# Attention and two expert layers on one core: the first ranked weight matrix loaded behind the eight gate-side matrices

### What is the reference?

```python
x = attention(q, k, v)                     # 8 x 8 heads x 576 x 64 -> 4608 x 512
# first expert layer: soft slots
c = softmax(x @ phi, rows); d = softmax(x @ phi, columns)
slot_out[e] = relu((d.T @ x)[e] @ w1[e]) @ w2[e]        # 8 experts, 4 slots each
x = c @ slot_out                                        # rank 32
# second expert layer: each token to its best expert
e_idx = argmax(x @ w_gate)                              # v1, v2 are this layer's w1, w2
for e in range(8):
    mask = e_idx == e
    h = relu(x[mask] @ v1[e])                           # 512 -> 1024
    out[mask] = gate * sigmoid_gate * (h @ v2[e])       # 1024 -> 512
```

### What was edited?

The queue now issues the load of ranked matrix 0 behind that of first matrix 7, instead of in front of first matrices 6 and 7. The two sums of ranked matrix 0 on ScalarE move from between the steps of gate matrices 2 to 5 to the two sides of `g_hi(7)`; its join and scale on VectorE, and its spread on TensorE, move behind the turn of tile 2 and the second `hidden`. `relu` of the first tile still follows `w_hi(0, 1)` in ScalarE's list.

```diff
@@ sync
             sp.wait_ge(slot_o_done, 7)
             load_v1(5)
-            sp.wait_ge(order_ready, 1)
-            load_v2(0)
             sp.wait_ge(slot_o_done, 8)
             load_v1(6)
             sp.wait_ge(g_parts_done, 2)
             load_v1(7)
+            sp.wait_ge(order_ready, 1)
+            load_v2(0)
             sp.wait_ge(g_parts_done, 10)
             load_v2(1)
@@ scalar
             g_hi(2)
-            w_sum(0, 0)
             keep_parts(5)
             g_sum(5)
             g_hi(3)
-            w_sum(0, 1)
             keep_parts(6)
             g_hi(4)
             g_sum(6)
@@
             keep_parts(7)
             g_sum(7)
             g_hi(6)
+            w_sum(0, 0)
+            g_hi(7)
+            w_sum(0, 1)
             w_hi(0, 0)
-            g_hi(7)
             w_hi(0, 1)
@@ vector
             g_scale(4)
-            w_join(0)
             g_scale(5)
             g_low(4)
             g_low(5)
             set_experts()
             g_scale(6)
-            w_scale(0)
             for p in (0, 1, 2):
                 take(p, tile_at(p), p, 16)
             g_low(6)
@@
             turn(0, 0)
             turn(1, 1)
             g_low(7)
+            turn(2, 2)
+            w_join(0)
+            take(3, tile_at(3), 0, 32)
+            w_scale(0)
             w_back(0)
-            turn(2, 2)
-            take(3, tile_at(3), 0, 32)
             w_low(0, 0)
             low(0, 0, 0)
@@ tensor
             fold_up(6)
             spread_g(6)
-            spread_w(0)
             fold_up(7)
             spread_g(7)
@@
             turn(2, 2)
             pe.wait_ge(cs_copied, 2)
             hidden(1, experts[1])
+            spread_w(0)
             turn(3, 0)
             keep_busy(5, 5)
```

### Where does the old version spend its time?

How to read it: one execution, slowest core, us unless ns; L and a number is a source line. 1 busy time by engine, 2 the same in 40 slices (tenths; PEclk the granted TensorE clock), 3 DMA queues, 4 the chain that set the end, 5 groups by cost and what they waited for, 6 DMA issues and landing times.

```text
span 480.3 us, 11902 instructions
## 1 busy us (share of the span) xinstructions
PE 413.6 (86%) x4492; PEld 245.3 (51%) x4492; DVE 289.4 (60%) x543; ACT 231.6 (48%) x360; POOL 184.4 (38%) x129
## 2 busy tenths in 40 slices
PE   0488899998878989788959999999999999999981
PEld 0366777776745656423334554555554444444440
DVE  5897979997123000398767577667668675555530
ACT  1456668776342332167872657567566522222200
POOL 1664664563302010001233364455445445544220
PEclk9999999999897999799977999999999999999996
DMA  8979797889968999999995111751611111111110
GB/s 289 388 272 395 270 347 278 297 325 394 379 242 318 399 397 397 408 411 401 393 351 174 56 63 54 258 188 46 223 48 47 47 49 47 49 49 48 45 45 22
DMA packets 45031, 106.98 MB, mean 223 GB/s; under 512 B 4720, under 2 KB 5808, under 8 KB 44976
## 3 DMA queue, kind: packets, MB, share of 16 engines
q1 hardware_dynamic: 38048, 95.43, 53.4%
q0 software_dynamic: 4816, 10.06, 6.3%
q10 hardware_dynamic: 2112, 0.71, 0.6%
HBM read 96.25 MB, written 11.88 MB: 225 GB/s over the span
## 4 chain that ended last, share of the span: by engine, by line
PE 70%; DVE 10%; DMA 7%; issue 6%; ACT 3%; POOL 3%; SPq 0%; POOLq 0%; DVEq 0%
PE banks L1793 40%; DMA big<-in_q 5%; PE banks L1430 5%; PE banks L1597 4%; PE banks L1619 3%; PE banks L1783 3%; PE banks L1464 2%; PE banks L1507 2%; POOL big L555 2%; PE banks L1671 2%; PE banks L1479 1%; DMA tok<-token_rows,token_of 1%; DVE ring L1336 1%; PE banks L1526 1%; DVE big L930 1%
## 5 line engine op out<-in xcount | busy, mean ns | idle before, releaser
L1793 PE MATMUL banks<-big,work 128*128 (+1 forms) x864 | 195.7, 381 | 4.8 <-DVE ring L1336 3.5
L1793 PEld LDWEIGHTS banks<-big,work 128*128 128x128 f16 x864 | 83.5, 98 | 97.6 <-issue 8.9
L887 ACT ACTIVATE work<-banks 128x512 f16<-128x512 f32 x86 | 46.1, 597 | 93.6 <-PE banks L1783 93.3
L598 POOL DMA_INDIRECT out<-ring,token_of x43 | 43.5, 1012 | 107.7 <-DVE ring L1313 65.4
L590 POOL DMA_INDIRECT tok<-token_rows,token_of x43 | 65.0, 1511 | 39.3 <-DVE token_of L1280 16.3
L1336 DVE TENSOR_SCALAR ring<-banks,tok,unscale 128x512 f32<-128x512 f32 x43 | 34.8, 810 | 71.7 <-PE banks L1793 56.3
L1323 DVE SCALAR_TENSOR_TENSOR work<-banks,work 128x512 f16<-128x512 f32 x86 | 55.1, 682 | 0.0
L1430 PE MATMUL banks<-big 64*64 64x128 f32 x1152 | 39.3, 285 | 10.3 <-ACT big L621 6.0
L555 POOL TENSOR_TENSOR big<-big 128x1152 f32<-128x1152 f32 x16 | 33.6, 2119 | 29.6 <-DVE big L949 29.6
L548 POOL TENSOR_TENSOR big<-big 128x2304 f32<-128x2304 f32 x8 | 32.4, 4052 | 26.7 <-DVE big L930 26.7
L1430 PEld LDWEIGHTS banks<-big 64*64 64x64 f32 x1152 | 34.6, 141 | 14.8 <-issue 7.8
(11 more groups left out here) (237 smaller groups left out, 568.5 us busy)
## 6 DMA issues: line engine op xcount, KB each, us to landing
big<-in_moe_w SPq DMA_DIRECT2D x28, 1024.0 KB, 16.8
big<-in_moe_w SPq DMA_DIRECT2D x9, 2048.0 KB, 14.1
big<-in_k SPq DMA_DIRECT2D x8, 1152.0 KB, 5.8
big<-in_q SPq DMA_DIRECT2D x8, 1152.0 KB, 12.0
big<-in_v SPq DMA_DIRECT2D x8, 1152.0 KB, 9.3
ring<-in_moe_w SPq DMA_DIRECT2D x4, 2048.0 KB, 15.6
ring<-in_moe_w SPq DMA_DIRECT2D x8, 1024.0 KB, 11.6
kvg<-in_moe_w SPq DMA_DIRECT2D x1, 2048.0 KB, 9.1
```

Of the source, the lines that this page charges most:

```text
L598: pool.indirect_dma_start(out=out, out_offset=bass.IndirectOffsetOnAxis(ap=token_of[:, t:t + 1].bitcast(U32), axis=0), in_=y_out[n], in_of ...
L887: act.activation(h_hi[m][:, b * 512:(b + 1) * 512], psum[2 * n + b], ACT.Relu).then_inc(h_hi_ready, 1)
L1793: last = pe.matmul(psum[4 + n], h[m][:, j * P:(j + 1) * P], w_pair[:, ds(slot, 1), w, j, :].rearrange("p o n -> p (o n)"), start=j == 0 an ...
```

### How long did it take before?

| what | value |
|---|---|
| median of 3 runs | 483.93 us |
| profiled execution | 482.0 us, span 480.3 us |
| granted TensorE clock, mean | 0.96 of full |
| PE busy | 413.6 us (86%) |
| DVE, ACT, POOL busy | 289.4, 231.6, 184.4 us |
| chain that ended last | PE 70%, DVE 10%, DMA 7%, issue 6%, ACT 3% |
| second-layer matmuls with `v2` (L1793) | 40% of the chain |
| weight loads of 1 MB (half a matrix) | 28 into `big`, 16.8 us from issue to landing |

### Did it help?

Run time went up by 1.3%.

| what | before | after |
|---|---|---|
| median | 484.03 us (4 runs, 480.68 to 484.91) | 489.22 us (4 runs, 488.25 to 489.85) |
| ratio, 95% interval | | 1.013 (1.008 to 1.0181) |
| the same again, beside 17 runs of before | 484.12 us | 489.66 us (6 runs), 1.0117 (1.0087 to 1.0148) |
| span of the profiled execution | 480.3 us | 487.5 us |
| granted TensorE clock, mean | 0.96 | 0.951 |

A forecast was written before the change was run, and what follows sets the result against it. The prediction took a relay of small steps, not the saturated load queue, to set the stage's end. It summed 483.9 + 4.1 (later second-layer start) + 0.5 (clock) = 488.5 us, range 483.5 to 492.

The forecast's parts named there:

- the other side: Reordered loads land the gathers up to 1.6 us earlier and the first relu waits less than counted; time near 482.5 us.
- The shorter queue in front of the last gate-side matrices: Projection with matrix eight loses about 1 us of waiting, but VectorE waits for the third gather; nothing gained ahead of 248.45.
- The second sum, at the new place: On ScalarE it runs from 246.6 to 248.7; the spread waits on TensorE for both hidden stages, ending at 250.8.
- The high parts (1.99 us each) push the first relu back: On ScalarE the first relu moves from 249.15 to about 255.8; first second-layer matmuls start at 259.1, plus 4.1 us.
- The clock: At the first 24 second-layer matmuls, the longer pause may hold the clock down longer: 0 to 2.5 us, say 0.5.

### Why was the prediction right?

The forecast was 488.5 us (483.5 to 492), from a start of 483.9; measured was 489.22 beside 484.03 us. The main cause of the loss is the order of steps at the first tiles. The join and the spread of the ranked matrix's sums and the scale made from them are late; what they wait for last is the spread's place on TensorE, behind the second hidden stage. So the matrix's first high part begins only 3.50 us behind the first hidden matmul. The first tile's relu still stands on ScalarE behind both high parts, and on VectorE the low part of the first hidden values still stands behind the first low part of the matrix, which waits for the first high part. The first second-layer matmul therefore comes 10.66 us behind the first hidden one instead of 6.57. From there to the end it took 225.28 us before and 226.62 after, so nothing gives these 4.09 us back.

The forecast was less sure of this than its sum: a change within 1% had the largest chance (0.50), and 1.3% slower, which came, had 0.46. The time that it named for the other side, 482.5 us (483.9 less 1.6 is 482.3), also lies below its own range.

- *The shorter queue in front of the last gate-side matrices buys nothing.* Right, as far as the traces resolve it. The projection with matrix eight became 1.03 us shorter (2.97 to 1.94 us), but VectorE waits for the third gather of token rows in front of the steps that lead to the first hidden matmul: from its issue to its landing 6.85 us before, 6.68 after. With the old load order put back alone the distance stayed at 10.66 us, with 0.90 and 1.10 us of waiting again in the projections with matrices seven and eight.
- *The second sum, at the new place, ends at 248.7 and the spread waits for both hidden stages.* Right, and the order of the two matters: in the trace after, the sum is done at 250.28 us, the hidden stages let the spread begin at 252.40. With the loads and both sums at their old places and only join, spread and scale late (and the last factor's high part ahead of the matrix's two, as in the change), the kernel still took 489.39 us at a distance of 10.66 us. The sums' own move costs nothing as long as the spread stands there. The join had ended only 0.44 us ahead of the spread, so the spread's place is the last of the late steps by little.
- *The high parts (1.99 us each) push the first relu back, and the first second-layer matmul from 255.02 to 259.1.* The number is right to the tenth: the relu begins 7.30 us behind the first hidden matmul instead of 0.70, and 260.88 less the 1.77 us by which the first hidden matmul already lay later is 259.11. The mechanism is half of what the trace shows. The prediction went by ScalarE's list alone; on VectorE the first low part of the matrix (2.35 us, from 255.76 to 258.11) stands ahead of the low part of the first hidden values, and it ended when the relu's first half did (258.12). That both ways took equally long is luck: the one that was left out cost nothing more. With the two relus put ahead of the high parts and, on VectorE, the low part of the first hidden values ahead of that of the matrix, the distance was 8.01 us and the time 484.67 us: 2.65 us of the loss are these two orders together, and the other 1.44 us the late scale. ScalarE works its list strictly in order. The Trainium skill's page "TensorE: Matmul & The Clock Gate", section "Architectural detail: the array is 16× 32×32, not 1× 128×128", says so of the queues of ScalarE and VectorE, and the trace agrees: the relu's input was complete at 251.4 us and ScalarE stood idle for 3.44 us up to 253.72, yet the relu began at 257.52, when the second high part was done.
- *The clock: 0.5 us, for 0 to 2.5.* The mechanism was right, the term too small for the first profile: the 24 matmuls took 7.80 us instead of 6.41, 1.39 us more. In a second profile of the same kernel they took 6.94, or 0.53 more. TensorE stood still 4.29 us in the first and 5.00 us in the second. In windows of half a microsecond the granted clock had come up to 1.00 (2.4 GHz) at 256.0 and 254.0 us and was back at 0.50 (1.2 GHz) from 259.5 and 257.0 us, within the pause, and it rose again only within the 24. With 22 instead of 5 idle-filling matmuls the pause shrank to 1.44 us, the clock stayed at 1.00 and the 24 took 5.34 us. The same page's section "HAM oscillation — how this bites in real kernels" tells of pauses between bursts of matmuls that bring the clock back to its half, so that the next burst starts slowly; the traces with these two pauses agree. They do not show that the pause has to be long: with the relus put first the clock fell as well, behind pauses of 0.37 and 1.27 us, and the 24 took 7.04 us. The whole forecast lies 0.7 us below the median, less than the 0.86 us between these two sizes, so the medians do not tell which is the better one.
- *The way to the other side, earlier gathers, up to 1.6 us.* It did not happen: the third gather landed 10.6 us behind the token list before (232.81 to 243.40) and 10.4 us after (234.78 to 245.20).

Left open is whether the kernel with the relus put first is really slower than before: it measured 0.4 us above it, its trace shows 2.06 (1.44 in the distance, 0.63 in the 24 matmuls), and the interval of its ratio (0.9969 to 1.0036) ends at 1.7 us. Open too is what moving only the spread, only the relus or only VectorE's step would give.

### What carries over to other kernels?

When a preparation step is moved late on an engine with an in-order list, look for what stands behind it there, and in the lists of the engines that wait for it: the steps that feed the bottleneck engine should come first, in each list, and the move is to be priced at the first use by that engine, not by how long the moved step takes. A saturated queue is no reason to reorder it before one has seen that what lands earlier is what ends the wait; here it was a small gather. And a pause of TensorE can be paid twice, once as the pause and once as slow matmuls behind it; fillers helped here only when they lasted nearly until the real work came, which has to be counted at the high clock, at which they run out sooner.

### What did the runs show of the hardware?

Fillers can run out early because the clock rises while they run: 13 matmuls of 512 columns took 3.60 us instead of some 5.6 (an estimate: 13 times the 0.43 us that lay between the weight loads of two fillers at 251.11 and 251.54 us in the kernel before). They left a gap of 3.04 us, and the clock fell 1.4 us after the gap had ended, while a gap of 1.44 us behind 22 of them kept it. The length of the gap alone does not tell: in the kernel with the relus first, the gaps around the third hidden stage were 0.37 and 1.27 us, and the clock was lost all the same. The same kernel on the same path had 6.94 us in one execution and 7.80 us in another for the same 24 matmuls, so a single profile prices such a clock loss to about 0.9 us only. The eight hidden matmuls of the third tile took 1.13 us at a granted clock of 1.00 in the kernel with 22 fillers, 1.16 us at 0.50 in the kernel after, and 0.61 us in the steady loop: what made them slow was not the clock, and no run here shows what it was.
